# Queries and keys laid out as dims by tokens, and four low exponentials per pair on VectorE

## The diff under test

The host now lays q and k out with 128 rows for a pair of heads (two times 64 dims) and 768 tokens along a row, where they were rows of tokens before. The T items are gone: ScalarE rounds hi_rows straight from the loaded tile, and GpSimd makes lo_rows from it. In steady pairs the low exponentials of steps 1 to 4 are made by VectorE (other steps in the first and the last pair); ScalarE writes the full exponential of such a step back over the scores in PSUM, and the scores two steps later wait for VectorE. The five copies of parts for the second head, formerly on SyncE's queue, are issued by ScalarE in steps 5 to 9. J items move from steps 2 and 3 to steps 3 and 4, and the last five items of a preparation are made within the first two steps of the pair itself. At the start, J takes the raw tile in full precision, and a few matrix products whose output is not used are added. At the end, the first hidden product of the dense layer comes before both of the last two steps' value products.

```diff
-_T = [("T", 0, x, h) for x in "qk" for h in (0, 1)]
+_X = [(x, h) for x in "qk" for h in (0, 1)]
-STEP_ITEMS = [_T[0:2], _T[2:4], _J[0:2], _J[2:4], _M[0:3], _M[3:6], _M[6:9], _M[9:12],
-              _M[12:14] + _MT[0:1] + _M[14:15], _M[15:18], _M[18:21], _M[21:24]]
-ITEMS = sum(STEP_ITEMS, []) + _MT[1:2]
+STEP_ITEMS = [[], [], [], _J[0:2], _J[2:4], _M[0:3], _M[3:6], _M[6:9], _M[9:12],
+              _M[12:13] + _MT[0:1] + _M[13:14], _M[14:17], _M[17:20]]
+LEFT_ITEMS = [_M[20:23], _M[23:24] + _MT[1:2]]
+ITEMS = sum(STEP_ITEMS + LEFT_ITEMS, [])
-PLACES = [(5, 5), (4, 4), (2, 4), (0, 2), (0, 3, 9), (3, 4, 8), (1, 4, 7), (0, 3, 4),
-          (0, 3, 8, 9), (2, 4, 7), (0, 4, 7), (0, 2, 6)]
-LEFT_PLACE = 3
-VALUES_AT = 6
+PLACES = [(), (), (), (2, 6), (2, 6), (1, 4, 7), (1, 4, 7), (1, 4, 7), (1, 4, 7),
+          (0, 5, 8), (1, 4, 7), (1, 4, 7)]
+LEFT_PLACES = [(1, 4, 7), (0, 6)]
+FIRST, STEADY, LAST = range(3)
+PARTS_AT = (5, 6, 7, 8, 9)
+HIGH_AT = (2, 3), (0, 1)
+LOW_AT = (2, 3), (1, 2)
+VALUES_AT = 6, 3
+LOW_ON_DVE = (4, 5, 8, 9), (1, 2, 3, 4), (1, 3, 5, 7, 9, 11)
+LOW_ON_POOL = tuple(tuple(s for s in range(STEPS) if s not in mine) for mine in LOW_ON_DVE)
...
+        raw_q = sb("raw_q", [P, S], F32, am)
+        raw_k = sb("raw_k", [P, S], F32, am)
...
 @block.sync
             def load_qk(head, s=(qk_in, qk_in)):
-                for raw, rows, signal in ((raw_q, q_t, s[0]), (raw_k, k_t, s[1])):
-                    for a in (0, 1):
-                        sp.dma_start(raw[:, :, a, :], rows[:, bass.ds(head + a, 1), :].rearrange("p o (j d) -> p (o j) d", d=D)).then_inc(signal, 16)
+                for raw, rows, signal in ((raw_q, q, s[0]), (raw_k, k, s[1])):
+                    sp.dma_start(raw[:], rows[bass.ds(head * D, P), :]).then_inc(signal, 16)
...
                 spread_parts(p + 1, 1 - u, 0)
-                spread_parts(p + 1, 1 - u, 1)
...
 @block.tensor
-                    for j in range(3):
-                        rows = raw[:, 3 * h + j].rearrange("p a d -> p (a d)")
-                        last = pe.transpose(bank[:, j * P:(j + 1) * P], rows, ident)
+                    last = pe.matmul(bank[:, 0:HALF], proj_f[:, "qk".index(x), :], raw[:, cols], start=True, stop=True)
...
+            def scores(p, u, s, kind):
                 pe.wait_ge(exp_done, STEPS * p + s + 1)
+                if s >= 2 and s - 2 in LOW_ON_DVE[kind]:
+                    wait_low(pe, p, s - 2, kind)
...
-            for _ in values(PAIRS - 1, 1, STEPS - 2):
-                pass
             hidden(0, 0, 0)
-            for _ in values(PAIRS - 1, 1, STEPS - 1):
-                pass
+            for s in (STEPS - 2, STEPS - 1):
+                for _ in values(PAIRS - 1, 1, s, LAST):
+                    pass
...
 @block.scalar
+            def exponentials(p, s, kind):
                 act.activation(probs_hi[s % RING][:, :, 0:HALF], score_ps[s % 2][:, :, 0:HALF], ACT.Exp, scale=float(D) ** -0.5)
-                act.wait_ge(probs_ready, STEPS * p + s + 1)
-                act.activation(probs[s % 2][:, :, 0:HALF], score_ps[s % 2][:, :, 0:HALF], ACT.Exp,
+                on_dve, turn = low_turn(p, s, kind)
+                if on_dve:
+                    full = score_ps[s % 2]
+                else:
+                    act.wait_ge(probs_pool, turn + 1)
+                    full = probs[LOW_ON_POOL[kind].index(s) % 2]
+                act.activation(full[:, :, 0:HALF], score_ps[s % 2][:, :, 0:HALF], ACT.Exp,
                                scale=float(D) ** -0.5).then_inc(exp_done, 1)
...
+                    if not last and s in PARTS_AT:
+                        act.wait_ge(lo_ready, NX * (p + 1) + NX)
+                        parts_to(act, 1 - u, 1, [PARTS_AT.index(s)])
...
 @block.vector
             def low_exponentials(p, s):
                 dve.wait_ge(exp_done, STEPS * p + s + 3)
-                dve.tensor_tensor(probs_lo[s % RING][:], probs[s % 2][:], probs_hi[s % RING][:].bitcast(F32),
-                                  ALU.subtract).then_inc(probs_ready, 1)
+                dve.tensor_tensor(probs_lo[s % RING][:, :, 0:HALF], score_ps[s % 2][:, :, 0:HALF],
+                                  probs_hi[s % RING][:, :, 0:HALF].bitcast(F32), ALU.subtract).then_inc(probs_dve, 1)
...
 @block.gpsimd
+            def split_low(p, x):
+                raw, j = raw_q if x == "q" else raw_k, "qk".index(x)
+                for h in (0, 1):
+                    cols = slice(h * HALF, (h + 1) * HALF)
+                    pool.wait_ge(hi_ready, NX * p + _X.index((x, h)) + 1)
+                    pool.tensor_tensor(lo_rows[:, j, cols], raw[:, cols], hi_rows[:, j, cols].bitcast(F32),
+                                       ALU.subtract).then_inc(lo_ready, 1)
...
 def kernel(**inputs):
+        if name in ("q", "k"):
+            a = a.reshape(B * H, P, KT, D).transpose(0, 3, 2, 1).reshape(B * H * D, S)
```

More of the change, by code:

```diff
@@ L372, in features_to, with parts_to @@
             part_to(queue, k_mask[u][a], 0, hi_rows, 1, a, feature_in[a])
[L374 to L379, removed]
+        def parts_to(queue, u, a, which=range(5)):
+            parts = ((q_hh, 0, hi_rows, 0), (q_hh, 1, hi_rows, 0), (k_hl, 0, hi_rows, 1),
+                     (q_lm, 0, lo_rows, 0), (k_hl, 1, lo_rows, 1))
+            for i in which:
+                dst, below, rows, j = parts[i]
+                part_to(queue, dst[u][a], below, rows, j, a, score_in[a])
         def query_masks_to(queue, u, first=False):
@@ L663, in own_shift_row, with nothing @@
                 return last
+            def nothing(out, start, stop):
+                pe.matmul(out, spare[:, 0:out.shape[0]], spare[:].unsqueeze(1).to_broadcast([P, HALF // P, P]),
+                          start=start, stop=stop)
             def prep(p, u, idx):
@@ L706, in prep @@
                     for i in range(KT // 2, KT):
+                        if i > KT // 2:
+                            for _ in range(2):
+                                nothing(value_ps[0:SHIFT_ROW + 1, 1, 0:HALF], False, False)
                         last = own_shift_row(i)
@@ L726, in scores @@
                 if isinstance(p, int) and (p, s) == (0, 0):
+                    for _ in range(3):
+                        nothing(work_ps[:, 0, 0:HALF], True, True)
                     pe.wait_ge(own_shift, 2)
@@ L759, in pair @@
                     else:
-                        todo = [(0, NI - 1)] if s == 0 else []
-                        places = [LEFT_PLACE] if s == 0 else []
+                        todo = [(0, idx) for idx in LEFT_TODO[s]] if s < len(LEFT_TODO) else []
+                        places = list(LEFT_PLACES[s]) if s < len(LEFT_TODO) else []
                         if with_prep:
@@ L773, in pair @@
                     prepare(0)
-                    for _ in scores(p, u, s):
+                    for _ in scores(p, u, s, kind):
                         place += 1
@@ L801, in _ @@
                 if kind == "M" and h == 0 and x == KT // 2:
+                    pe.wait_ge(const_in, 16)
                     own_masks(0)
@@ L808, in _ @@
             pe.wait_ge(zeros_ready, NZERO)
-            pair(0, 0, first=True)
+            pe.wait_ge(proj_ready, 1)
+            pair(0, 0, kind=FIRST)
             with pe.Fori(0, PAIRS // 2 - 1) as it:
@@ L812, in _ @@
                 pair(2 * it + 2, 0)
-            pair(PAIRS - 1, 1, with_prep=False)
+            pair(PAIRS - 1, 1, kind=LAST)
             def hidden(n, c, s):
@@ L1097, in split_high @@
                         act.wait_ge(score_in[a], 80 * p)
-                act.wait_ge(work_full, NI * p + idx + 1)
-                act.copy(hi_rows[:, "qk".index(x), h * HALF:(h + 1) * HALF],
-                         work_banks(p, idx)[0][:, 0:HALF]).then_inc(hi_ready, 1)
+                raw = raw_q if x == "q" else raw_k
+                for h in (0, 1):
+                    cols = slice(h * HALF, (h + 1) * HALF)
+                    act.copy(hi_rows[:, "qk".index(x), cols], raw[:, cols]).then_inc(hi_ready, 1)
             def split_values(p, u):
@@ L1134, in split_wi, with pair @@
                 act.copy(wi_hi[:, s], raw_in[:, s]).then_inc(wi_hi_ready, 1)
-            def pair(p, u, hp_before, first=False, last=False):
+            def pair(p, u, hp_before, kind=STEADY):
+                first, last = kind == FIRST, kind == LAST
                 for s in range(STEPS):
[L1138 to L1141, removed]
+                    if not last and s in HIGH_AT[kind]:
+                        split_high(p + 1, "qk"[HIGH_AT[kind].index(s)])
+                    exponentials(p, s, kind)
                     if s == LAG - 1 and not first:
@@ L1153, in pair @@
                         split_wi(s - LAG - 1, 0, s - LAG - 1)
-            act.dma_start(cst[:, 0:C_EARLY], const[:, 0:C_EARLY]).then_inc(const_in, 16)
             act.dma_start(proj2[:], proj).then_inc(proj_in, 16)
-            for idx in range(NTI):
-                split_high(0, idx)
-            for idx in range(NTI):
```

(65 more changed lines are left out.)

139 lines of the change are left out of this document (72 added, 67 removed).

## The computation

```python
# attention: q, k, v are (2, 8, 768, 64), proj is (64, 6)
q_bits = (np.einsum('bhsd,dk->bhsk', q, proj) > 0)
k_bits = (np.einsum('bhsd,dk->bhsk', k, proj) > 0)
mask = q_bucket[:, :, :, None] == k_bucket[:, :, None, :]   # bucket: the six bits as a number
scores = scale * np.matmul(q, k.transpose(0, 1, 3, 2))
scores = np.where(mask, scores, -1000000000.0)
scores = scores - np.max(scores, axis=-1, keepdims=True)
attn = np.exp(scores)
attn = attn / (np.sum(attn, axis=-1, keepdims=True) + 1e-09)
attention = np.matmul(attn, v)
# dense layer: x is attention as (1536, 512), w_in (512, 2048), w_out (2048, 512)
h = x @ w_in
x = (h * (1.0 / (1.0 + np.exp(-h)))) @ w_out
# experts: one of eight per token, for tokens with a positive skip score
h = np.maximum(xc[mask] @ w1[e], 0.0)
y[mask] = gate_w[mask, None] * (h @ w2[e])
```

## Baseline

| | before |
|---|---|
| median of three runs | 644.75 us (643.65 to 645.96) |
| time of the profiled execution | 644.73 us |
| its span in the profile | 642.8 us |
| TensorE (PE) busy | 627.2 us, 98% |
| VectorE (DVE) busy | 410.2 us, 64% |
| ScalarE (ACT) busy | 393.0 us, 61% |
| GpSimd (POOL) busy | 368.3 us, 57% |
| transposes of q and k (L688), 40 to 240 us | 72, busy 9.9 us |
| last subtraction of the attention ends | about 257.6 us |

### Profiler output for the unedited kernel

One profiled execution on the slowest core, in us unless ns is written; L12 is line 12 of the kernel. 1 busy time (PEld: TensorE's weight loads), 2 busy tenths in 40 slices (PEclk: granted clock), 3 DMA queues, 4 the chain that ended last, 5 costly groups with the idle time before them and its releaser, 6 DMA issues.

```text
span 642.8 us, 10813 instructions
## 1 busy us (share of the span) xinstructions
PE 627.2 (98%) x3306; PEld 554.7 (86%) x3306; DVE 410.2 (64%) x741; ACT 393.0 (61%) x604; POOL 368.3 (57%) x260
## 2 busy tenths in 40 slices
PE   8899999999999999999999999999999999999996
PEld 6789999999999988888888888888888889889885
DVE  6687768686867777343334777336768447777682
ACT  3466777777778779444445665446656453767761
POOL 3567889898989874365555445554445824322321
PEclk9799999999999999999999999999999989999999
DMA  7866778695958753244345544454435656999710
GB/s 169 150 156 167 158 178 183 153 223 134 233 129 208 163 130 87 67 155 130 114 134 145 163 131 153 141 202 156 128 132 150 202 207 233 405 397 399 272 53 26
DMA packets 98076, 111.18 MB, mean 173 GB/s; under 512 B 36849, under 2 KB 63819, under 8 KB 98044
## 3 DMA queue, kind: packets, MB, share of 16 engines
q1 hardware_dynamic: 95522, 106.12, 57.9%
q0 software_dynamic: 1600, 3.10, 1.3%
q10 hardware_dynamic: 922, 1.57, 1.1%
HBM read 76.58 MB, written 13.45 MB: 140 GB/s over the span
## 4 chain that ended last, share of the span: by engine, by line
PE 59%; issue 20%; POOL 12%; DVE 4%; ACT 2%; DMA 1%; POOLq 1%; SPq 0%; ACTq 0%; DVEq 0%
PE value_ps L747 14%; POOL wo_lo L1788 7%; PE bank L996 6%; PE work_ps L703 6%; PE score_ps L729 5%; PE score_ps L724 5%; PE bank L821 5%; POOL wi_lo L1784 4%; PE bank L1036 3%; PE bank L1007 3%; PE work_ps L688 2%; PE bank L982 1%; PE bank L832 1%; PE bank L831 1%; PE bank L833 1%
## 5 line engine op out<-in xcount | busy, mean ns | idle before, releaser
L1755 POOL TENSOR_TENSOR probs_lo<-probs,probs_hi 128x772 fp32r<-128x772 f32 x84 | 159.6, 1902 | 36.3 <-ACT probs L1113 36.3
L1111 ACT ACTIVATE probs_hi<-score_ps 128x768 fp32r<-128x768 f32 x96 | 78.4, 817 | 53.2 <-PE score_ps L729 52.7
L1379 DVE TENSOR_REDUCE half_max<-work_ps 128x1 f32<-128x384 f32 x180 | 96.4, 553 | 22.4 <-PE work_ps L703 17.5
L1788 POOL TENSOR_TENSOR wo_lo<-raw_rows,wo_hi 128x512 fp32r<-128x512 f32 x48 | 62.2, 1296 | 82.0 <-ACT wo_hi L1181 81.9
L1482 DVE TENSOR_TENSOR gf<-bank,sig 128x512 f32<-128x512 f32 x48 | 33.2, 691 | 99.2 <-ACT sig L1195 99.2
L1784 POOL TENSOR_TENSOR wi_lo<-raw_rows,wi_hi 128x512 fp32r<-128x512 f32 x48 | 70.3, 1464 | 42.9 <-ACT wi_hi L1134 40.8
L1195 ACT ACTIVATE sig<-bank 128x512 f32<-128x512 f32 x48 | 28.7, 598 | 101.8 <-PE bank L821 101.7
L1113 ACT ACTIVATE probs<-score_ps 128x768 f32<-128x768 f32 x96 | 77.8, 811 | 0.0
L747 PE MATMUL value_ps<-probs_hi,v_hi 128*128 128x386 f32 x192 | 67.1, 350 | 2.5 <-DVE probs_lo L1402 1.4
L703 PE MATMUL work_ps<-k_mask,q_mask 76*128 76x384 f32 x184 | 65.5, 358 | 1.4 <-DVE half_max L1379 0.8
L747 PE MATMUL value_ps<-probs_lo,v_hi 128*128 128x386 f32 x192 | 66.6, 347 | 0.0
(11 more groups left out here) (238 smaller groups left out, 1386.5 us busy)
## 6 DMA issues: line engine op xcount, KB each, us to landing
w_raw<-in_moe_w SPq DMA_DIRECT2D x8, 2048.0 KB, 12.5
raw_rows<-in_moe_w_in SPq DMA_DIRECT2D x48, 256.0 KB, 2.9
raw_rows<-in_moe_w_out SPq DMA_DIRECT2D x48, 256.0 KB, 2.6
w_raw<-in_moe_w SPq DMA_DIRECT2D x16, 512.0 KB, 3.5
w_more<-in_moe_w SPq DMA_DIRECT2D x4, 2048.0 KB, 13.0
q_hh<-hi_rows SPq DMA_DIRECT2D x30, 192.0 KB, 3.5
expert_rows<-pad_rows SPq DMA_DIRECT2D x19, 257.0 KB, 4.9
raw_q<-in_q SPq DMA_DIRECT2D x16, 192.0 KB, 3.4
```

What stands on the lines that cost most here:

```text
L1111: act.activation(probs_hi[s % RING][:, :, 0:HALF], score_ps[s % 2][:, :, 0:HALF], ACT.Exp, scale=float(D) ** -0.5)
L1379: dve.tensor_reduce(half_max[a][:, x, h:h + 1], ps, AX.X, ALU.max).then_inc(work_free, 1)
L1755: pool.tensor_tensor(probs_lo[s % RING][:], probs[s % 2][:], probs_hi[s % RING][:].bitcast(F32), ALU.subtract).then_inc(probs_ready, 1)
L1788: pool.tensor_tensor(wo_lo[:, s, :], raw_out[:, s, :], wo_hi[:, s, :].bitcast(F32), ALU.subtract).then_inc(wo_ready, 1)
```

## Measured

The kernel needs nearly the same time, 0.47% more.

The kernel after the change takes 647.59 us (median of 7 runs, 646.7 to 650.05), the kernel before 644.75 us (median of 7, 643.17 to 646.64): a ratio of 1.0047, 95% interval 1.003 to 1.0065. It is slower by about 0.5%, and the forecast was 635 us.

What follows compares the result with a forecast made beforehand. TensorE was taken to set the pace during the attention. From 644.75 us: 9.2 off for transposes, 3.5 back for ScalarE's crowding, 1.5 off at the start, 2.5 off at the last pair, giving 635 us, 627.5 to 643 in 8 of 10.

Steps and rivals of the forecast that it cites:

- the end of the attention: Last pair, its low exponentials shared by VectorE and GpSimd: no longer ends on VectorE's two subtractions of 1.83 us; about 2.5 us saved.
- the seven pairs that prepare a next one: Pairs prepared inside the loop: seven lose 9.2 us of TensorE time, with 3.5 us taken back for ScalarE's crowding.
- the start: Kernel start: matrix products on the raw layout replace transpose, copy and split, with half as many loads; about 1.5 us saved.
- features spread earlier: End of the attention: part of the about 2.5 us gain forecast for the last pair.
- twelve transposes less: Each of seven pairs: three transposes hold the chain for 0.33 us, so a pair loses 1.3 us of TensorE.
- ScalarE's crowded first steps: Steps 0 to 2 of a pair: scores two steps later wait for ScalarE, then VectorE; 0.5 us a pair taken back.
- by its average, GpSimd had room: Each pair: GpSimd gives up four subtractions of 1.9 us and takes four splits, so should not become the limit on average.
- products on the raw layout: Start, behind the landing of k: they replace transpose, copy and split; with half the loads, about 1.5 us saved.
- The way it could end slower: Every pair: score bank held through two exponentials and VectorE's subtraction, TensorE stalls 2.2 us, giving 647 us; slower given 0.10.
- the five transfers on ScalarE's queue: Each pair: five issues at about 0.55 us bring ScalarE to 25.1 us, under TensorE's 28.3, but close.

## Looking back

### Why the prediction was wrong

The forecast was 635 us; the change took the kernel from 644.75 to 647.59 us. In the traces, whose spans differ by 3.8 us, the forecast's terms came out so: the end of the attention 6.0 us longer instead of 2.5 shorter, the seven pairs that prepare a next one 1.4 us shorter instead of 5.7, the start 0.5 us longer instead of 1.5 shorter. The rest of the program was 1.2 us shorter, which was not forecast and which no run explains.

**The main cause: the border to the dense layer.** The forecast put 2.5 us of gain at the end of the attention, features spread earlier among it, on the ground that the last pair's low exponentials (the remainders that rounding the exponentials leaves), now shared by VectorE and GpSimd, would no longer end on two subtractions of VectorE. Before the change TensorE waited there for 1.37 us, and no more than about that was to be had from it:

```profile
257.63 0.44 PE L747 MATMUL value_ps<-probs_hi,v_hi 128*128 128x386 f32 x1 [1.37 <-DVE probs_lo L1402]
```

(The 1.83 us of the chain of waits, up to 257.6 us, are the first of the two subtractions; the second ended at 258.45, and after the change the last one ended at 258.54.) The forecast added up work per engine and did not read in which order GpSimd does it. The change puts the first hidden product of the dense layer ahead of the value products of steps 10 and 11, the last two of the pair, and that product needs the low parts of x, the attention's output. GpSimd makes them behind its new low exponential of step 10. ScalarE's last high part of x and GpSimd after the change, in time order, and TensorE beside them:

```profile
254.08 0.51 ACT L1168 CAST xt_hi<-xf 128x384 fp32r<-128x384 f32 x1 [0.60 <-DVE xf L1459]
256.08 1.83 POOL L1806 TENSOR_TENSOR probs_lo<-probs,probs_hi 128x772 fp32r<-128x772 f32 x1 [2.85 <-ACT probs L1152]
257.87 1.94 POOL L1822 TENSOR_TENSOR xt_lo<-xf,xt_hi 128x384 fp32r<-128x384 f32 x2
```
```profile
256.73 0.33 PE L779 MATMUL value_ps<-probs_hi,v_lo 128*128 128x386 f32 x1
259.91 2.05 PE L855 MATMUL bank<-xt_hi,wi_hi 128*128 128x512 f32 x4 [2.85 <-issue]
```

The high parts of x were there by 254.6 us. GpSimd stood idle for 2.85 us up to 256.08, waiting for the exponential of step 10, and began the low parts only at 257.87; the hidden product followed at 259.91, and the value products behind it waited too though their operands were soon ready. In the kernel before, GpSimd had no low exponentials in this pair, made the last low part as soon as the high part was there, and the hidden product began earlier, behind the value products of step 10 and without a gap:

```profile
254.39 1.13 POOL L1763 TENSOR_TENSOR xt_lo<-xf,xt_hi 128x384 fp32r<-128x384 f32 x1 [1.04 <-ACT xt_hi L1129]
```
```profile
258.81 1.09 PE L821 MATMUL bank<-xt_hi,wi_hi 128*128 128x512 f32 x4
```

The trace names "issue" for the gap after the change, but the times name GpSimd, and a run shows it: with GpSimd making both low parts of x first and nothing else changed, the gap is gone and the kernel takes 644.28 us instead of 647.59, a shade below the 645.12 us of the kernel before on the same chip (ratio 0.9983, 0.9967 to 0.9999). So the border turned a small gain into a loss; that the gain without it is 0.8 us and not 9.75 lies with the pairs, the start and the last pair. The Trainium skill ("TensorE: Matmul & The Clock Gate", the table of specifications at its head) gives ScalarE, VectorE and GpSimd strict first-in-first-out queues; the trace agrees, an idle GpSimd did not pass over the blocked exponential.

The gap also cost clock. After 2.85 us without a matrix product the first twelve hidden products took 5.46 us and the next twelve 2.75, with a granted clock of 0.50 from 259.9 to 265.2 us: the first ran at the lower of the two levels, 1.2 GHz, for about all their length. With value products in part of the gap (two gaps of 0.91 and 0.66 us) the clock from 240 to 280 us was 1.00. The Trainium skill (the same page, "Part 1: The HAM clock gate") names these two levels, half rate for an engine that was idle; the trace agrees with 5.46 against 2.75 us. How long the clock stays down differs between traces: in those of three other variants with the same gap, of 2.86 or 2.87 us, the first twelve hidden products took 4.26 to 4.41 us from the first start to the start of the product behind them, after the change 5.26, at full clock 2.76. How long it was in the runs without a profile is not shown: the order with the value products of step 10 first again gained 3.2 us up to the first output product in its trace, and only 1.5 us in the median (646.08 us).

**The steady pairs: right mechanism, wrong size.** The forecast had twelve transposes less, 1.3 us a pair, and took back 0.5 us for ScalarE's crowded first steps. A steady pair went from 29.71 to about 29.3 us: about 0.9 us came back, not 0.5. Of that, 0.78 us is one wait, of the first value product of the pair. ScalarE, GpSimd and TensorE at the border of two pairs, in time order:

```profile
118.33 0.84 ACT L1145 ACTIVATE probs_hi<-score_ps 128x768 fp32r<-128x768 f32 x1
119.03 0.84 ACT L1152 ACTIVATE score_ps<-score_ps 128x768 f32<-128x768 f32 x1
119.89 0.85 ACT L1162 ACTIVATE den<-value_ps 1x384 f32<-1x384 f32 x2
```
```profile
117.67 1.02 POOL L1822 TENSOR_TENSOR xt_lo<-xf,xt_hi 128x384 f32 x1
118.64 1.85 POOL L1806 TENSOR_TENSOR probs_lo<-probs,probs_hi 128x772 fp32r<-128x772 f32 x1
```
```profile
120.73 0.42 PE L779 MATMUL value_ps<-probs_hi,v_hi 128*128 128x386 f32 x1 [0.78 <-ACT den L1162]
```

Two engines tie here. ScalarE had worked without a pause since 113.50 and ended the sums at 120.74; GpSimd had done so since 112.79 and ended the low exponential of step 0 at 120.49. The forecast saw the first and not the second: by its average, GpSimd had room. With GpSimd alone relieved of 1 us at that place the kernel took 646.37 us, the wait over the six pairs between the first and the last fell only from 4.2 to 3.3 us, and ScalarE held all of it; with both relieved it fell to 1.9 us, most pairs took 28.8 to 29.0 us, and the kernel took 643.38 us. (In the traces the pairs gave 0.8 us in the one run and 1.2 in the other; most of the rest lies at the border to the dense layer.) The forecast multiplied one pair's gain by seven. Of the six pairs five gave 2.3 us together, the sixth, which prepares the last pair, took 0.55 us longer, and the first pair 0.32 us longer: 1.4 us where the forecast had 5.7.

**The start: a gain that was not there.** The forecast had 1.5 us for products on the raw layout. The first exponential came 0.48 us later, and pair 0, the first, took 0.32 us longer. The products in full precision hold the chain for 2.93 + 1.12 us, from 6.23 to 10.28, and nothing is won by that over the transposes, copies and subtractions that they replace: the first row-maxima product began at 11.06 us, before the change at 11.07. In pair 0 the copies of the second head's parts go out only by 19.46 us and the last lands at 27.34, 9.54 us after its issue began; ScalarE may not overwrite the tile they are read from, waits 3.7 us, and TensorE then waits 4.4 us for the low parts of q. Behind that wait its granted clock was 0.50 from 33 to 37 us, a loss that the forecast did not have. Against it stands a gain: the kernel before had run at 0.50 to 0.54 from 21 to 28 us, and after the change the clock there was 1.00. The unused matrix products that the change adds come just ahead of that stretch, but no run left them out. These shares were read from the traces and not taken apart by a run.

**The last pair: open.** Its eleven steps up to the last exponential took 1.37 us longer. Half of its low exponentials moved from VectorE to GpSimd, 957 ns against 1926 by the groups after the change. The Trainium skill ("GPSIMD Engine Reference", "Elementwise — side-by-side cycle accounting") has GpSimd at about half VectorE's pace for an addition of two tiles; the trace agrees for this subtraction, with a ratio of 2.0. TensorE's weight loads lost 0.8 us in this pair to low exponentials of GpSimd. In the chain of waits, however, there stands a copy of VectorE that took 2.08 us beside one of them, and ended 0.3 us after it; before the change the same copy took 0.42 us with nothing on GpSimd beside it. GpSimd and VectorE after the change, then VectorE before:

```profile
251.33 1.90 POOL L1806 TENSOR_TENSOR probs_lo<-probs,probs_hi 128x772 fp32r<-128x772 f32 x1 [0.23 <-ACT probs L1152]
251.44 2.08 DVE L1484 CAST wo_hi<-raw_rows 128x512 fp32r<-128x512 f32 x1
```
```profile
248.21 0.42 DVE L1448 CAST wo_hi<-raw_rows 128x512 fp32r<-128x512 f32 x1
```

With GpSimd making the low parts of x first, an instruction of VectorE was stretched at that place too, the normalisation of x, to 2.24 us where it takes 0.61 in the steady pairs. No run undid the sharing alone, so what of the 1.37 us is due to the pace and what to the stretched instructions stays open.

**The way it could end slower.** The forecast named 647 us, close to the result, by a stall of 2.2 us in each pair because VectorE holds the scores in PSUM. That the time came so close is luck: TensorE waited for that subtraction 0.4 us in the whole program, and from 40 to 240 us no such wait is listed.

**What held.** The transposes left the chain, VectorE carried four low exponentials a pair without holding TensorE, and the five transfers on ScalarE's queue, the parts of q and k for the second head, were free: in a steady pair the exponential of the next step had 0.7 to 1.0 us of idle time ahead of it behind four of the five. With them back on SyncE's queue the kernel took 650.31 us, since a small transfer that the next scores need, the shift rows, then landed too late.

### What to carry to other kernels

Where a change moves work onto an engine with room, read that engine's program order around it: what stands behind the moved work, who waits for that, and whether the moved work itself waits for something late. When an engine loses 1.3 us, list every engine that had worked without a pause up to the same point; each of them can take the gain, and relieving one leaves most of the wait with the other. Moving a load or a copy by one step also moves every transfer queued behind it.

### What the runs showed that was not expected

A transfer of 3 KB landed 5.01 us after its issue when two loads of 384 KB had been issued on the same queue just ahead of it. One copy of 0.94 us moved by one step on ScalarE cost about 1 us in each pair, through a queue and a reciprocal on two other engines. A gap of 2.85 us on TensorE cost up to as much again in clock: 2.5 us in this trace (5.26 - 2.76), 1.5 to 1.7 us in three others with the same gap, while two gaps of 0.91 and 0.66 us cost none, nor did one of 1.13 us. Short gaps are not safe everywhere: in the kernel before, the stretch at half clock from 21 to 28 us followed only waits of less than 0.5 us each. A copy and a normalisation on VectorE took 2.08 and 2.24 us beside a low exponential of GpSimd, where the copy took 0.42 us before the change and the normalisation takes 0.61 us in the steady pairs.
